# The order of the transfers in a round: the next group's rows of x asked for ahead of the output's stores

### Which function is being tuned?

```python
# 1. a softmax over 7 weights per row and head; each row is a weighted sum of itself and the 6 rows before it
w = exp(weight_gen - max(weight_gen)); w = w / (sum(w) + 1e-9)        # (2, 4096, 8 heads, 7)
x = einsum('bshk,bskhg->bshg', w, windows_of_7_rows(x))               # (2, 4096, 8, 24)
# 2. and 3. two layers 192 -> 2048 -> 192
h = x @ moe_w_in;  x = (relu(h) ** 2) @ moe_w_out
h = x @ moe2_w_in; x = (h * sigmoid(1.702 * h)) @ moe2_w_out
```

### What was edited?

SP's loop is shifted by one load. The first load of the loop is issued ahead of it. In the loop, the load for the attention of group i+3 is issued after the attention of group i+2, and only then come the stores of the output of group i. The loop has 13 turns in place of 14, and the last round's stores join those behind the loop. No other engine's instructions change.

```diff
-            with sp.Fori(0, ROUNDS) as i:
-                sp.wait_ge(attn_done, i + 2)
+            def load_window(at):
                 sp.dma_start(window[:, 0:TG + PAD, :].rearrange("p t d -> p (t d)"),
-                             x_dram[:, bass.ds(i * (TG * D) + (2 * TG - PAD) * D, (TG + PAD) * D)]
-                             ).then_inc(window_in, 16)
+                             x_dram[:, at]).then_inc(window_in, 16)
+
+            FIRST = (2 * TG - PAD) * D
+            sp.wait_ge(attn_done, 2)
+            load_window(slice(FIRST, FIRST + (TG + PAD) * D))
+            with sp.Fori(0, ROUNDS - 1) as i:
+                sp.wait_ge(attn_done, i + 3)
+                load_window(bass.ds(i * (TG * D) + FIRST + TG * D, (TG + PAD) * D))
                 sp.wait_ge(out_ready, i + 2)
                 for r, b in ((1, 1), (1, 0), (0, 1), (0, 0)):
                     sp.dma_start(out_dram[r, b, :, bass.ds(i, 1), :, :], out_rows(r, b)).then_inc(out_done, 16)
-            for g in range(ROUNDS, GROUPS):
+            for g in range(ROUNDS - 1, GROUPS):
                 sp.wait_ge(out_ready, g + 2)
```

### What did one profiled run look like?

How to read it: one execution, slowest core, us unless ns; L and a number is a source line. 1 busy time by engine, 2 the same in 40 slices (tenths; PEclk the granted TensorE clock), 3 DMA queues, 4 the chain that set the end, 5 groups by cost and what they waited for, 6 DMA issues and landing times.

```text
span 1254.1 us, 25527 instructions
## 1 busy us (share of the span) xinstructions
PE 1174.2 (94%) x10252; PEld 1055.3 (84%) x10252; DVE 812.7 (65%) x723; ACT 633.5 (51%) x648; POOL 480.6 (38%) x249
## 2 busy tenths in 40 slices
PE   1799999999999999999999999999999999999997
PEld 1488897988989898897998989798887988979885
DVE  5888657576665756557576665756657575665553
ACT  1375554545546454454545545454454545545553
POOL 6866417072350905317071350905317071350000
PEclk9789999999999999999999999999999999999999
DMA  6230010010101001010010101001010010100000
GB/s 183 70 117 1 1 45 0 0 44 0 44 0 39 4 0 44 0 44 0 0 44 0 44 0 44 0 0 44 0 44 0 3 41 0 44 0 13 2 7 19
DMA packets 17413, 30.89 MB, mean 25 GB/s; under 512 B 1651, under 2 KB 14067, under 8 KB 17265
## 3 DMA queue, kind: packets, MB, share of 16 engines
q1 hardware_dynamic: 17392, 30.60, 8.4%
HBM read 24.30 MB, written 6.29 MB: 24 GB/s over the span
## 4 chain that ended last, share of the span: by engine, by line
PE 45%; POOL 21%; issue 15%; DVE 6%; DMA 5%; ACT 4%; SPq 3%; POOLq 0%; DVEq 0%; ACTq 0%
PE hidden L709 19%; POOL attn L313 18%; PE acc L720 9%; PE acc L728 8%; DMA window<-x 5%; PE acc L724 4%; SPq L370 3%; POOL term L290 2%; PE hidden L713 2%; DVE g_hi L562 2%; ACT first L444 2%; PE hidden L774 1%; DVE g_lo L569 1%; ACT gate L449 1%; POOL attn L310 1%
## 5 line engine op out<-in xcount | busy, mean ns | idle before, releaser
L709 PE MATMUL hidden<-xin,win 64*128 64x512 f32 x4064 | 702.7, 396 | 3.1 <-DVE gate L566 1.9
L720 PE MATMUL acc<-g_hi,wout 64*128 64x512 f32 x2032 | 558.2, 392 | 11.3 <-DVE g_lo L569 6.2
L709 PEld LDWEIGHTS hidden<-xin,win 64*128 64x128 f32 x4064 | 528.4, 189 | 40.8 <-DVE gate L566 2.2
L569 DVE TENSOR_TENSOR g_lo<-gate,g_hi 128x1024 fp32r<-128x1024 f32 x256 | 407.0, 1590 | 148.6 <-ACT g_hi L453 144.2
L444 ACT ACTIVATE first<-hidden 128x1024 f32<-128x1024 f32 x256 | 262.9, 1027 | 332.3 <-PE hidden L709 327.4
L720 PEld LDWEIGHTS acc<-g_hi,wout 64*128 64x128 f32 x2032 | 369.6, 186 | 47.7 <-DVE g_lo L569 24.3
L728 PE MATMUL acc<-g_lo,wout 64*128 64x512 f32 x1016 | 319.4, 394 | 0.0
L724 PE MATMUL acc<-g_lo,wout 64*128 64x512 f32 x1016 | 314.6, 389 | 0.0
L728 PE MATMUL acc<-g_hi,wout 64*128 64x512 f32 x1016 | 313.4, 388 | 0.0
L290 POOL TENSOR_TENSOR attn<-window,probs 128x768 f32<-128x768 f32 (+1 forms) x16 | 26.7, 1670 | 607.2 <-DMA window<-x 540.4
L562 DVE CAST g_hi<-gate 128x1024 fp32r<-128x1024 f32 x128 | 135.9, 1062 | 181.9 <-ACT gate L449 180.6
(11 more groups left out here) (68 smaller groups left out, 353.0 us busy)
## 6 DMA issues: line engine op xcount, KB each, us to landing
window<-x SPq DMA_DIRECT2D x14, 960.0 KB, 4.8
out<-work SPq DMA_DIRECT2D x64, 96.0 KB, 2.3
work<-moe_w_out SPq DMA_DIRECT2D x8, 384.0 KB, 3.3
work<-moe_w_in SPq DMA_DIRECT2D x4, 512.0 KB, 6.9
work<-moe_w_in SPq DMA_DIRECT2D x8, 256.0 KB, 4.2
probs<-weight_gen SPq DMA_DIRECT2D x1, 1568.0 KB, 16.4
window<-x SPq DMA_DIRECT2D x2, 384.0 KB, 13.2
window<-x SPq DMA_DIRECT2D x2, 283.5 KB
```

The lines of the kernel that those rows point to most:

```text
L569: nc.vector.tensor_tensor(g_lo[:, s.k, :], gate[:, s.k, :], g_hi[:, s.k, :], ALU.subtract).then_inc(g_ready, 1)
L709: return nc.tensor.matmul(hidden[:, s.slot, chunk, :], w[rows, wi, odd if chunk else even], xt[rows, xi, :], start=start, stop=stop)
L720: return nc.tensor.matmul(acc[b.acc][:, 0, :], wo[rows, 2 * b.j + c, wcols], g_hi[rows, b.k, c * N:(c + 1) * N], start=start, stop=False)
```

### How fast was the old version?

| | before |
|---|---|
| median of 3 executions | 1257.4 us (1257.18 to 1258.69) |
| the profiled execution, its time | 1255.9 us |
| the profiled execution, its span | 1254.1 us |
| mean granted TensorE clock in it | 0.974 of full |
| PE busy | 1174.2 us (94% of the span) |
| DVE busy | 812.7 us (65%) |
| ACT busy | 633.5 us (51%) |
| POOL busy | 480.6 us (38%) |

### Did it help?

Run time went down by 2.6%.

The changed kernel takes 1225.08 us, the median of four executions (1223.83 to 1225.57), against 1257.31 before, now the median of four as well (1257.18 to 1258.69). The ratio is 0.974, with a 95% interval of 0.9723 to 0.9757. The forecast was 1227. The profiled execution after took 1223.83 us, the fastest of the four, at a mean granted clock of 0.991 (before 0.974).

What follows compares the result with a forecast made beforehand. The prediction took TensorE to bound the kernel. It forecast 16.1 us (wait) plus 17.5 (clock) less 3.1 (contention), 30.5 us off the profiled 1255.9, so 1225.4; with 1.5 for the median 1226.9, rounded to 1227, range 1221 to 1238.

Steps and rivals of the forecast that it cites:

- Bound and start of POOL: TensorE bounds; POOL's attention waits for DVE's quotients, not the load, starting 2.36 us earlier, some 1.8 us after L543.
- Step 1: TensorE's turn of the attention's result: second part (wait, turn, p8) 1.24 us shorter, 16.1 us in thirteen rounds.
- Step 2: TensorE's clock behind the turn no longer falls: 1.46 us in each of twelve rounds, 17.5 us saved.
- Step 3: First part (p0 to p7): attention now beside p0 costs 0.24 us a round, 3.1 us in thirteen rounds.
- The other end: Attention beside p0, counted from the start of p0's cast: 0.72 us lost a round, 9.4 us in all.
- a sign of being wrong: Rounds 1 to 13 not repeating round 0, entered with DVE's cast 1.11 us after the quotients, against 1.59 in round 5.
- The sum: Whole kernel: 16.1 us for the wait plus 17.5 for the clock less 3.1 for contention, 30.5 us saved.
- The contention: Rival: p0 under the attention loses 2.30 us a round on DVE, only 3.7 us saved, 1253.7; chance 0.04.
- the whole wait: Rival: no wait for DVE's gate behind the turn, so 47.0 us won, 1210; chance 0.06.
- once or twice: Rivals on TensorE's clock: one fall a round, 1246, chance 0.07; two falls a round, slower, about 1265, chance 0.02.

Runs made afterwards that it cites:

- experiment 2: The changed kernel with its load put between the third and the fourth store: 1258.3 us, ratio 0.9997 to the kernel before.
- experiment 3: The changed kernel with its load put between the second and the third store: 1249.09 us, ratio 0.9929 to the kernel before.
- experiment 4: The changed kernel with one wait more on POOL, whose attention waits for p1's hidden product: 1261.0 us, ratio 1.0027 to the kernel before.
- experiment 1: The changed kernel with its load put behind the wait for the output, still ahead of the four stores: 1226.28 us, ratio 0.9753 to the kernel before.
- Experiment 5: The kernel before with 8 more products, thrown away, on TensorE ahead of the turn in each round: 1240.88 us, ratio 0.9868.
- Experiment 8: The turn of the attention's result put one pair later, behind p8: 1219.12 us from the kernel before, 1223.23 us from the changed one.
- experiment 9: The changed kernel with DVE's quotients for the next attention moved behind the turn of the round before: 1266.62 us, ratio 1.0071 to the kernel before.

### Why was the prediction right, and where it was not?

**Bound and start of POOL: right.** POOL waits for the quotients, 1.79 us after their first instruction starts (forecast 1.8), and the stores cost nothing where they are.

**Step 1, the wait at the turn: right in size, and its reason holds only at the two ends.** The second part at full clock went from 7.72 to 6.43 us, 1.29 against the 1.24 forecast, and the wait for the gate is 1.00 to 1.06 us, 1.08 in round 0. I held that POOL's end comes 2.36 us earlier because its start does. Between the two kernels that is nearly so: in round 5 the end came 2.56 us earlier, of which 2.37 are the start, as the attention itself takes 30.12 us before (484.11 to 514.23) and 29.93 after (470.85 to 500.78). In between it fails. A start at 2.50 us ended at 32.43, again 29.93 behind the start; starts from 2.64 to 4.34 us (rounds 1 to 13 of experiments 2 and 3 and of the kernel before) all ended at 33.99 to 34.29; from 4.47 to 4.76 us the end moved with the start again, 29.84 to 29.89 behind it. The end has a ledge, and its front edge is p0's cast at 2.60 us.

The wait follows the order at the cast more strictly than the end does: 2.2 to 2.3 us for every start from 2.64 to 4.76 us, none ahead of the cast. The prediction had no such edge in it. By its reason alone, experiment 2 should have kept most of the gain, and it kept nothing. The number held because the step was read whole from round 0, and because the quotients let POOL go 0.8 us ahead of the cast. That the new start falls on this side was in round 0's rows, but the prediction did not see it as the condition. To that extent it was luck.

The rows allow a reading of the step. Before, POOL's last sum ends at 514.23, 1.67 us behind the end of the last subtraction of DVE that lies beside it (p6's, 511.21 and 1.35); after, it ends at 500.78, 1.09 us ahead of the end of the same one (500.52 and 1.35). In the kernel before and in experiments 2 to 4 it is 1.66 to 1.67 us behind in every round with the cast first; in the changed kernel, in experiment 1 and in round 2 of experiment 3 it is 1.08 to 1.09 us ahead. So the two engines are in one of two fixed steps, and TensorE, whose products wait for DVE, is in step with them. The page of each profile shows which of POOL's instructions is the long one, first before, then after:

```profile
L313 POOL TENSOR_TENSOR attn<-attn,term 128x768 f32<-128x768 f32 (+1 forms) x96 | 251.8, 2623 | 1.3
...
L290 POOL TENSOR_TENSOR term<-window,probs 128x768 f32<-128x768 f32 (+1 forms) x96 | 162.3, 1698 | 10.4 <-POOL attn L313 9.8
```

```profile
L290 POOL TENSOR_TENSOR term<-window,probs 128x768 f32<-128x768 f32 (+1 forms) x96 | 209.1, 2185 | 10.4 <-POOL attn L313 9.8
...
L313 POOL TENSOR_TENSOR attn<-attn,term 128x768 f32<-128x768 f32 (+1 forms) x96 | 194.7, 2028 | 1.3
```

Before, the sum is long (2.62 us in the mean, against 2.03), after, the multiplication (2.19 against 1.70). That the order at p0's cast decides is shown by experiments 2 and 3; why each order keeps itself up for 30 us is only argued. The Trainium skill (SBUF — State Buffer, "Who interferes with whom") says that whoever issues first gets the shared ports for the whole instruction, and the 2.00 us of the cast behind POOL against 0.69 ahead of it agree.

**Step 2, the clock: right.** No window behind a turn is at half clock any more. Experiment 5 sets it apart from the wait: 16.9 us from 1257.79 to 1240.88, forecast 17.5 for twelve falls.

**Step 3, the attention beside p0: right, at the lower end as taken.** The first part went from 32.07 to 32.37 us, 0.30 against 0.24. Experiment 8 measures the term by itself, with no wait for POOL in either kernel: 72.41 - 72.17 = 0.24 us a round. The other end, 0.72, is out. The prediction named a sign of being wrong, that the rounds might not enter like round 0, and they did not: the cast comes 1.59 us behind L554, as behind L549 before, and not 1.11, and it takes 1.29 us and not 1.77. It ends at the same 3.89 us after the quotients' first instruction as in round 0, and the entry cost nothing.

**The sum.** From L543 of round 1 to that of round 13 it was 901.09 us before (179.66 to 1080.75) and 871.41 after (178.55 to 1049.96), 29.7 us less; from there to the end of the span 173.35 and 172.04, 1.3 less. Together 31.0 against 30.5. The remaining 1.1 us of the 32.1 between the two spans lie ahead of round 1, where the profiled kernels differ among themselves without an edit there: L543 of round 0 came between 105.0 and 109.5 us in them.

**The rivals.** The contention did not eat the gain (0.24 us a round in experiment 8). The wait for the gate kept 1.00 to 1.06 us a round, so the whole wait was not won. The clock did not fall, once or twice.

### What carries over to other kernels?

A load that stands in one queue behind stores which wait for a late result is late by that result; but what it is worth to move it ends at the next thing that holds its user, and here 3.5 of 40 us were enough. A wait on TensorE should be priced with the clock behind it, and a round of the same trace in which the wait happens to be absent gives the price of both and the next wait too. Where two engines hold each other up, the finish need not follow the start: here starts over 1.7 us ended within 0.3 us of each other. So try more than one start before trusting a proportion, and also look for a later reader in place of an earlier writer, which here was worth more (1219 against 1225 us).

### What was not expected of the hardware?

- 0.14 us in the start of one POOL instruction (2.50 and 2.64 us after L543, in the same run) decided on a wait of 2.2 us on TensorE 31 us later.
- The wait at the turn was 2.21 to 2.27 us for every start of POOL from 2.64 to 4.76 us, in over 50 rounds of four kernels (before, and experiments 2 to 4).
- The clock behind such a wait does not always fall: in experiment 4 it stayed up in three rounds of 73.9 us and fell in those of 75.4 to 75.6, with waits of 2.21 to 2.25 us in both, and in experiment 3 it stayed up in round 3. Why is open. In experiment 9 it fell in five rounds where TensorE stood 1.20 and 1.93 us one soon after the other, and stayed up in seven with the same two waits.
